# Values product of the later batches in two passes instead of three, low keys on GpSimd

### Which function is being tuned?

```python
def _attn_ref(q, k, v, f):
    scores = scale * np.matmul(q, k.transpose(0, 1, 3, 2))
    cum = np.cumsum(np.log(np.clip(f, 0.0001, 1.0)), axis=-1)
    decay = cum[:, :, :, None] - cum[:, :, None, :]
    scores = np.where(causal, -1000000000.0, scores + decay)
    attn = np.exp(scores - np.max(scores, axis=-1, keepdims=True))
    attn = attn / (np.sum(attn, axis=-1, keepdims=True) + 1e-09)
    return np.matmul(attn, v)

def _moe_ref(x, w_gate, w_val, w_out):
    g = x @ w_gate
    return (g * (1.0 / (1.0 + np.exp(-g))) * (x @ w_val)) @ w_out

def _moe2_ref(x, w_gate, w1, w2):
    P = ...                       # softmax of x @ w_gate, balanced in 8 rounds
    for e in range(E):
        out += P[:, e:e + 1] * (np.maximum(x @ w1[e], 0.0) @ w2[e])
```

### What was edited?

In batches 1 to 3 the values product makes two passes instead of three. One operand of 128 columns holds high values and low values side by side where zeros stood, and is multiplied with the high and with the low probabilities; the high-value part lands on one half of the partitions and the low-value part on the other. `x_lo` on VectorE then subtracts the high part as before and, in a second operation, adds the other half of the partitions. The low keys of these batches move from VectorE to GpSimd, right behind the low queries. In one of the two orders `T0` stands one gated piece later. Batch 0 is computed as before.

```diff
--- before.py
+++ after.py
@@ -136,7 +136,7 @@
 
 ALONE_ORDER = "T2p T3p S0 S1 S2 P0p S3 T0 P1p T1"
 FIRST_ORDER = "g T0 g g S3 T1 g g g T2 g g T3 g"
-ORDERS = ["g g g S0 S1 P0p g S2 P1p T0 g g g T1 S3 g g T2 g g T3",
+ORDERS = ["g g g S0 S1 P0p g S2 P1p g T0 g g T1 S3 g g T2 g g T3",
           "g g S0 g P0p S1 g S2 g g g T0 P1p g S3 g T1 g g T2 T3"]
 NEXT_ORDER = "g g S0 g g S1 P0p g P1p g g S2"
 
@@ -341,7 +341,7 @@
         s_score = sem("scores_done"); s_bias = sem("scores_biased"); s_exp = sem("exp_done")
         s_den = sem("den_done"); s_rec = sem("rec_done"); s_norm = sem("probs_normed")
         s_pt = sem("probs_turned"); s_pth = sem("probs_t_hi_done"); s_ptl = sem("probs_t_lo_done")
-        s_pv = sem("values_summed"); s_xh = sem("x_hi_done"); s_xl = sem("x_lo_done")
+        s_pv = sem("values_summed"); s_xh = sem("x_hi_done"); s_xl = sem("x_lo_done"); s_xr = sem("x_rest_done")
         s_rh = sem("route_hi_done"); s_rl = sem("route_lo_done")
 
         s_gv = [sem("gate_value_loaded0"), sem("gate_value_loaded1")]
@@ -442,6 +442,12 @@
 
             return first_batch(i) and j < NH
 
+        def k_lo(eng, i, j):
+
+            eng.wait_ge(s_qkhi, heads(i, j, 1, 1))
+            k = QKS[HD:PARTS, 1, :]
+            eng.tensor_tensor(k, QKRAW[HD:PARTS, 1, :], k.bitcast(F32), ALU.subtract).then_inc(s_klo, 1)
+
         def score_at(i, j, t):
             return (S_AT0 if alone_scores(i, j) else S_AT)[t]
 
@@ -472,6 +478,23 @@
             (q0, q1), r0 = HALVES[k], HD * (j % 2)
             return (dst[(i + 1) % 2][r0:r0 + HD, j % NH // 2, q0:q1],
                     PS[r0:r0 + HD, out_at(i, k):out_at(i, k) + q1 - q0])
+
+        def x_under(i, j, k):
+
+            (q0, q1), r0 = HALVES[k], HD * (1 - j % 2)
+            return PS[r0:r0 + HD, out_at(i, k):out_at(i, k) + q1 - q0]
+
+        def v_split(i, j):
+
+
+            if first_batch(i):
+                return VH[:, :, HD:2 * HD], VL[:, :, HD:2 * HD]
+            c = 0 if j % 2 else 2 * HD
+            return VL[:, :, HD:2 * HD], VL[:, :, c:c + HD]
+
+        def joined(i, j, k):
+
+            return heads(i, j, 2, k + 1) - 2 * NH
 
         def x_place_kt(i, c, dst, k):
 
@@ -741,10 +764,14 @@
 
                 if (kind, b) == ("S", 3) and head_exists(i, a + 1) and behind(i, lag, "q_lo"):
                     q_lo(i, a + 1)
+                    if not first_batch(i):
+                        pool.wait_ge(s_qlo, heads(i, a + 1, 1, 1))
+                        k_lo(pool, i, a + 1)
+                        pool.wait_ge(s_klo, heads(i, a + 1, 1, 1))
                 if (kind, b) == ("T", 0) and behind(i, lag, "v_lo"):
                     pool.wait_ge(s_vhi, heads(i, a, 1, 1))
-                    pool.tensor_tensor(VL[:, :, HD:2 * HD], VRAW[:], VH[:, :, HD:2 * HD].bitcast(F32),
-                                       ALU.subtract).then_inc(s_vlo, 1)
+                    hi, lo = v_split(i, a)
+                    pool.tensor_tensor(lo, VRAW[:], hi.bitcast(F32), ALU.subtract).then_inc(s_vlo, 1)
                 piece = weight_piece(i, kind, a, b)
                 if piece and behind(i, lag, "g_lo"):
                     g_lo(*piece)
@@ -811,7 +838,7 @@
             def v_hi(i, j):
                 act.wait_ge(s_v, heads(i, j, 32, 32))
                 need(act, s_pv, heads(i, j, 2, 0))
-                act.activation(VH[:, :, HD:2 * HD], VRAW[:], ACT.Copy).then_inc(s_vhi, 1)
+                act.activation(v_split(i, j)[0], VRAW[:], ACT.Copy).then_inc(s_vhi, 1)
 
             def x_hi(i, j, k):
 
@@ -1026,17 +1053,16 @@
                     last = dve.tensor_tensor(lo, src, hi.bitcast(F32), ALU.subtract)
                 last.then_inc(s_ptl, 1)
 
-            def k_lo(i, j):
-
-                dve.wait_ge(s_qkhi, heads(i, j, 1, 1))
-                k = QKS[HD:PARTS, 1, :]
-                dve.tensor_tensor(k, QKRAW[HD:PARTS, 1, :], k.bitcast(F32), ALU.subtract).then_inc(s_klo, 1)
-
             def x_lo(i, j, k):
                 dve.wait_ge(s_xh, heads(i, j, 2, k + 1))
                 hi, src = x_place(i, j, k, XH)
                 lo, _ = x_place(i, j, k, XL)
-                dve.tensor_tensor(lo, src, hi.bitcast(F32), ALU.subtract).then_inc(s_xl, 1)
+                if first_batch(i):
+                    dve.tensor_tensor(lo, src, hi.bitcast(F32), ALU.subtract).then_inc(s_xl, 1)
+                else:
+                    dve.tensor_tensor(lo, src, hi.bitcast(F32), ALU.subtract).then_inc(s_xr, 1)
+                    dve.wait_ge(s_xr, joined(i, j, k))
+                    dve.tensor_tensor(lo, x_under(i, j, k), lo.bitcast(F32), ALU.add).then_inc(s_xl, 1)
 
             def work(i, lag, kind, a, b):
                 if kind == "S" and behind(i, lag, "bias"):
@@ -1059,8 +1085,8 @@
 
                 if kind == "S" and behind(i, lag, "norm"):
                     norm(i, a, b)
-                if (kind, b) == ("S", 3) and head_exists(i, a + 1) and behind(i, lag, "k_lo"):
-                    k_lo(i, a + 1)
+                if (kind, b) == ("S", 3) and head_exists(i, a + 1) and behind(i, lag, "k_lo") and first_batch(i):
+                    k_lo(dve, i, a + 1)
                 if kind == "G" and behind(i, lag, "silu"):
 
                     dve.wait_ge(s_sig, steps(i, a, GF, b + 1))
@@ -1129,7 +1155,7 @@
                 dve.tensor_tensor(w[:, S4], w[:, A12], w[:, S2], ALU.subtract).then_inc(s_ws, 1)
 
             dve.sem_inc(s_ya, KT)
-            k_lo(-1, 0)
+            k_lo(dve, -1, 0)
             batches(dve, work)
 
 
@@ -1380,7 +1406,10 @@
                     if q < q1:
                         ph, pl = (x[:, PT_STEP * k + q:PT_STEP * k + q1] for x in (PTH, PTL))
                         vh, vl = VH[:, k, c:c + PARTS], VL[:, k, c:c + PARTS]
-                        passes += [(q, vh, ph), (q, vh, pl), (q, vl, ph)]
+                        if first_batch(i):
+                            passes += [(q, vh, ph), (q, vh, pl), (q, vl, ph)]
+                        else:
+                            passes += [(q, vl, ph), (q, vl, pl)]
                 for x, (q, v, p) in enumerate(passes):
                     last = pe.matmul(PS[:, at + q - q0:at + q1 - q0], v, p, start=x == 0,
                                      stop=x == len(passes) - 1, skip_group_check=True)
```

### What does the profiler show before the change?

The page is one execution under the profiler, slowest core; times in us unless marked ns, Lnnn a source line. Parts: engine busy times, 40 slices in busy tenths (PEclk is TensorE's granted clock), DMA queues, the critical chain, the costliest instruction groups (busy, mean ns, idle before and its releaser), DMA issues.

```text
span 2268.6 us, 34798 instructions
## 1 busy us (share of the span) xinstructions
PE 2206.6 (97%) x12570; PEld 2023.5 (89%) x12570; DVE 1619.3 (71%) x3445; ACT 1047.9 (46%) x1884; POOL 1196.7 (53%) x977
## 2 busy tenths in 40 slices
PE   5799999999999999999999999999999999999999
PEld 4699999999999888888889889898898888988988
DVE  6879889889877677766677666666677666666665
ACT  5667767767733334333343333333443333333332
POOL 6656656656447335454455554544556545445443
PEclk8799999999999999999999999999999999999999
DMA  5333333333231021212212222122122321221221
GB/s 143 92 96 109 111 97 109 112 96 109 75 100 57 29 72 59 75 56 75 72 59 75 91 68 75 56 75 73 58 75 64 95 75 56 75 74 58 75 65 66
DMA packets 142011, 178.58 MB, mean 79 GB/s; under 512 B 10448, under 2 KB 112848, under 8 KB 138768
## 3 DMA queue, kind: packets, MB, share of 16 engines
q1 hardware_dynamic: 141840, 176.36, 25.7%
HBM read 171.53 MB, written 4.79 MB: 78 GB/s over the span
## 4 chain that ended last, share of the span: by engine, by line
PE 83%; DVE 7%; ACT 3%; issue 3%; DMA 2%; POOL 1%; SPq 0%; DVEq 0%; POOLq 0%; ACTq 0%
PE psum L1317 50%; PE psum L1457 30%; PE psum L1385 2%; DMA qk_raw<-qk 1%; PE psum L1363 1%; DVE gated_hi L1080 1%; DVE gated_lo L1083 1%; ACT probs L795 1%; DVE probs_t_lo L1026 1%; DVE probs L1002 1%; DVE qk_split L1033 1%; DVE probs L1020 1%; POOL decay L682 1%; ACT L795 1%; ACT L884 1%
## 5 line engine op out<-in xcount | busy, mean ns | idle before, releaser
L711 POOL TENSOR_TENSOR w_pieces_lo<-w_pieces,w_pieces_hi 128x768 fp32r<-128x768 f32 x192 | 406.5, 2139 | 731.7 <-DVE w_pieces L1129 731.7
L1250 DVE SCALAR_TENSOR_TENSOR acc<-psum,route_p,acc 128x512 f32<-128x512 f32 x516 | 385.6, 748 | 235.5 <-PE psum L1317 235.2
L1317 PE MATMUL psum<-u_hi,hidden_lo 128*128 128x512 f32 x1152 | 457.4, 397 | 0.0
L1317 PE MATMUL psum<-u_lo,hidden_hi 128*128 128x512 f32 x1152 | 455.0, 395 | 0.0
L1457 PE MATMUL psum<-x_pieces_hi,w_pieces_hi 128*128 128x384 f32 x1344 | 449.5, 334 | 0.0
L1457 PE MATMUL psum<-x_pieces_hi,w_pieces_lo 128*128 128x384 f32 x1344 | 449.1, 334 | 0.0
L1317 PE MATMUL psum<-u_hi,hidden_hi 128*128 128x512 f32 x1152 | 448.0, 389 | 0.0
L913 ACT ACTIVATE hidden_hi<-z 128x384 fp32r<-128x384 f32 x288 | 148.9, 524 | 417.7 <-DVE z L1219 208.0
L839 ACT ACTIVATE w_pieces_hi<-w_pieces 128x768 fp32r<-128x768 f32 x192 | 183.4, 955 | 253.3 <-DMA w_pieces<-w_expert 207.0
L1457 PEld LDWEIGHTS psum<-x_pieces_hi,w_pieces_hi 128*128 128x128 f32 x1344 | 252.5, 188 | 23.9
L1457 PE MATMUL psum<-x_sums_lo,w_pieces_hi 128*128 128x384 f32 x768 | 258.2, 336 | 0.0
(11 more groups left out here) (134 smaller groups left out, 4250.6 us busy)
## 6 DMA issues: line engine op xcount, KB each, us to landing
w_pieces<-w_expert SPq DMA_DIRECT2D x192, 256.0 KB, 3.2
u_raw<-w_expert SPq DMA_DIRECT2D x96, 512.0 KB, 4.7
g_raw<-w_gated SPq DMA_DIRECT2D x24, 1024.0 KB, 5.0
qk_raw<-qk SPq DMA_DIRECT2D x64, 288.0 KB, 4.4
g_raw<-w_gated SPq DMA_DIRECT2D x24, 512.0 KB, 3.7
neg_cum_rows<-neg_cum SPq DMA_DIRECT2D x32, 288.0 KB, 4.6
out<-acc SPq DMA_DIRECT2D x18, 256.0 KB, 3.4
v_raw<-v_main SPq DMA_DIRECT2D x32, 128.0 KB, 2.1
```

The lines of the kernel that those rows point to most:

```text
L711: pool.tensor_tensor(WL[n % 2][:, a:b, :], WR[n % 2][:, a:b, :], WH[n % 2][:, a - A22:b - A22, :].bitcast(F32), ALU.subtract).then_inc(s_w ...
L1250: dve.scalar_tensor_tensor(out=acc, in0=y, scalar=p, in1=acc, op0=ALU.mult, op1=ALU.add)\
L1317: last = pe.matmul(out_ap, a, b, start=start and i == 0, stop=stop and i == len(passes) - 1)
```

### What were the times without the change?

| | before |
|---|---|
| median of 3 runs | 2270.21 us (2269.8 to 2271.35) |
| the profiled execution | 2270.36 us |
| its span | 2268.6 us |
| TensorE matmul (PE) busy | 2206.6 us, 97% |
| TensorE weight load (PEld) busy | 2023.5 us, 89% |
| VectorE (DVE) busy | 1619.3 us, 71% |
| GpSimd (POOL) busy | 1196.7 us, 53% |
| ScalarE (ACT) busy | 1047.9 us, 46% |
| mean granted TensorE clock | 0.988 of full speed |

### Did it help?

Slower: a run takes 0.53% more time than it did.

| | before | after |
|---|---|---|
| median | 2270.78 us (2267.0 to 2272.51, 6 runs) | 2282.01 us (2281.21 to 2285.01, 6 runs) |
| ratio, 95% interval | | 1.0053 [1.0042, 1.0064] |
| the profiled execution | 2270.36 us, span 2268.6 us | 2285.01 us, span 2283.2 us |

The changed kernel is slower by 11.2 us; 15 us faster was forecast, with a range of 5 to 23 us faster.

What follows compares the result with a forecast made beforehand. TensorE was taken to bound the attention of batches 1 to 3 (busy 59.56 of 60 us), VectorE close behind. 2270.2 - 20.4 saved + 5 for latency = 2255 us, range 2247 to 2265; faster 0.85.

Steps and rivals of the forecast that it cites:

- 20.4 us off TensorE, nearly all on the path that sets the end: Values product, batches 1 to 3: 14 of 21 matmuls left, 0.85 us less per head, 24 heads, 20.4 us.
- The waits of 4.5 us for the low halves: Transposes on TensorE already waited 4.5 us for VectorE's low halves; named among the latency that eats into the gain.
- The join makes each half later by about 0.6 us, I take off 5 us: Low halves on VectorE: join delays each about 0.6 us, faster TensorE meets VectorE at 93%; 5 us of gain lost.
- so neither takes the gain away by its sum: VectorE loses 1147 ns low keys a head, gains joins, sum unchanged; GpSimd gains at most about 1776 ns, 20 of 60 us free.
- The strongest other side: Low keys on GpSimd late for next head's scores, or slowing VectorE, 1 us a head, 24 us: about 2274 us; slower 0.07.

### Why the forecast of a faster kernel was wrong

**The main cause.** In the interleaved stage TensorE's time was not what set the end, although it was busy for 59.56 of 60 us. The time that two passes save stands ahead of transposes that wait for VectorE, so most of it became waiting; and the join put one more dependent VectorE operation into exactly that wait. Two passes alone, put into the kernel before, gave 3.5 us (2268.5 to 2265.0 us), not 20.4. With the low keys on GpSimd and the new order added, and still without the join, 2.4 us were left (2270.3 to 2268.0 us; the 1.1 us between the two are within the noise). The join then cost 14.1 us (2268.0 us without it, 2282.0 us with it). These steps lead from one kernel to the other, so their sum, +11.7 us against the +11.2 us measured, is no check of its own. Nor are they fixed prices: with the third pass put back, join, low keys and order together cost only 9.4 us (2270.3 to 2279.8 us). The join alone, in the kernel before, was not run.

**"20.4 us off TensorE, nearly all on the path that sets the end": this step failed.** The size was right: a head's values product went from 2.55 to 1.66 us, and with two passes alone TensorE's busy time in one batch fell from 165.5 to 159.0 us. Its place on the path was wrong: the batch fell by only 2.4 us, because TensorE's idle time rose from 4.3 to 8.45 us, 3.2 us of it in waits for the low halves. Three batches won 7.1 us so, and by the medians half of that was lost again behind the stage (in the profiled execution with two stretches at half the clock and a wait for ScalarE's routing logits of 2.06 instead of 0.51 us). The converse holds too: three passes put back into the changed kernel took 2279.8 us against 2282.0 us. A busy share says that an engine has no gaps, not that the gaps stay closed when its work shrinks. The waits of 4.5 us for the low halves in the profile before were a sign that a chain through ScalarE and VectorE arrived only just in time. The Trainium skill, Perfetto Trace Analysis, section Identifying the Most-Contended Engine, calls the engine with the highest occupancy the most contended and the one to optimize first, and would have TensorE's headroom judged by its matmul work or by the busy share of its weight loads. In this trace the weight loads were busy for 58.21 of 60 us of the stage, and still only 3.5 of 20.4 us were to be gained; here the measurement decides against the rule.

**"The join makes each half later by about 0.6 us, I take off 5 us": right mechanism, mis-sized.** The join took 489 and 422 ns and VectorE's sum stayed about as it was (147.6 and 148.3 us a batch), both as forecast. What it cost was 14.1 us. It came after a values half that ends 0.66 us sooner, and at one place the wait of the transposes grew from 0.63 to 2.01 us: 0.66 us by the shorter half, 0.53 us by the join, 0.19 us by a subtraction that ended later. TensorE idled 11.2 us a batch where it idled 7.9 us without the join, and because its clock was half for part of the batch it was busy for 163.3 instead of 160.1 us with as many matmuls. How much of the 14.1 us is clock and how much is waiting is not settled: with the old order the batch had no half-clock stretch and was as long (174.45 against 174.55 us), with 13.9 us of idle time.

**VectorE trades the low keys for the join, GpSimd has the time for them, "so neither takes the gain away by its sum": true of VectorE, not quite of GpSimd.** The low keys took GpSimd 1427 ns a head, less than the 1776 ns allowed for. But on GpSimd alone they made the kernel before 6.1 us slower (2268.5 to 2274.6 us), although GpSimd had time. VectorE's other operations became longer: the low gated part went from 774 to 840 ns, and 2.7 us of the 9.1 us a batch that the low keys had taken came back. Within the change this decided nothing: with the low keys back on VectorE it took 2282.4 us against 2282.0 us.

**The strongest other side, low keys too late for the scores or VectorE slowed by 1 us a head, was half right.** The scores' weight loads waited for the low keys for 1.1 us in all three batches together; the slowing exists, but as the whole of what low keys on GpSimd cost the kernel before it explains at most 6.1 us. The 2274 us that this side gave are 8 us short of the 2282 us measured, and its cause is not the main one.

**The new order** was not priced in the forecast. By the medians it saves 5.1 us of what the change costs (2287.1 us with the old order); the batch is equally long with either order, so where it saves them stays open.

### What carries over to other kernels?

Before pricing a saving on a busy engine, follow its next wait: if the instruction after the saved work waits for a chain through other engines, most of the saving can end there, however busy the engine is. An operation that a trade adds is priced by where it stands in its engine's queue, and not by the sum of that engine's work: 1.1 us of low keys a head, moved back to VectorE, left the changed kernel's time as it was, while 0.9 us of join in front of a waiting transpose cost 14 us in 24 heads. A trade of TensorE passes for VectorE work is best tried in its two halves, which here gave -3.5 us for the passes and +14.1 us for the join behind them.

### What did the runs show of the hardware?

Where the waits grew, a lower TensorE clock came with them. In the kernel after, the granted clock fell to half, 1.2 of 2.4 GHz, six times in the interleaved stage, for 3.41 us each. The windows around one fall, after the wait of 2.01 us that ended at 323.56 us, where the transposes go on (us; PE, PEld, DVE, ACT, POOL busy (x count); PEclk, DMA share, GB/s):

```profile
321.00:324.50 3.50, 1.49 (x13) 1.28 (x12) 3.43 (x10) 1.55 (x3) 2.10 (x2) 0.99 0.07 19
324.50:327.91 3.41, 3.41 (x18) 3.05 (x17) 2.70 (x8) 3.28 (x6) 1.49 (x3) 0.51 0.23 46
327.91:331.40 3.49, 3.49 (x28) 3.41 (x26) 1.70 (x4) 2.72 (x6) 3.33 (x3) 1.00 0.38 128
```

In these 3.41 us TensorE did 18 instructions where the next 3.49 us had 28. All six falls came within 1.5 us after waits of 2.01 to 2.07 us for the join. In this stage none came in the kernel before, in the kernels without the join, whose longest waits there were about 1.5 us, and with the join behind three passes, whose longest was 1.6 us. A wait of 2 us is not enough by itself: with the old order five of six such waits were not followed by a fall. Nor is it needed: with the low keys back on VectorE two of four falls came after waits of 0.3 and 1.1 us that ended 1.8 us apart. Behind the stage, after the same wait of 1.81 us for VectorE, the clock fell with two passes alone and did not in the kernel before. What else decides it these runs do not show.

GpSimd and VectorE get in each other's way on SBUF. In the timeline of the kernel after, the copy of the gated high part takes 0.30 us at 320.05 us, when no GpSimd instruction runs, and 0.85 us at 321.53 us, where it ends at 322.38 us, shortly after GpSimd's subtraction ends at 322.21 us. The Trainium skill, SBUF — State Buffer, section Who interferes with whom, says that the two share a pair of ports, which VectorE takes for casts and copies in a two-port mode and, for reading, for operations with two inputs in SBUF, and that whichever engine comes first holds it for its whole instruction; this trace agrees, with 0.85 against 0.30 us. Throughout the stage this copy took 0.29 or 0.30 us where no GpSimd operation ran beside it, and up to 1.44 us where one did; which mode it runs in no run here shows. VectorE's subtraction for the low halves, which reads PSUM, took 0.47 us at 322.30 us under GpSimd's next operation, no more than its mean of 484 ns. It works the other way too: GpSimd's low queries took 1776 ns while VectorE made the low keys beside them, and 1448 ns with the low keys behind them on GpSimd.
